# Input transposes, constant copies, one group of scores and the token mixer's share in another order

## The edit

Four things are reordered, in the list of fills and alike in the loops of TensorE, ScalarE and VectorE; no arithmetic is added or removed.

- `turn_x` of steps 0 and 1 goes from behind the channel mixer's pieces to the head of the step.
- ScalarE's four copies of constants go from step 0 to step 2 of the first phase, ahead of the drain of the first k product.
- The scores of group 12 (`scores_late`) go behind the q and k products and the channel pieces of their step.
- `mixed` starts with the products of wo and adds those of hn, after the wait for hn, at the end of the accumulation.

```diff
--- before.py
+++ after.py
@@ -887,6 +887,10 @@
         done = [max(turns_till(i) for i in range(k + 1)) for k in (j, j + 1)]
         return range(done[0], done[1])
 
+    def scores_late(n):
+
+        return n == PAIRU
+
     def late_turn(n):
 
         u = (n - PAIRU) // 2 - 2
@@ -912,7 +916,9 @@
         a, m = p, p - 1
         for j in range(NSTEP):
             n = j - ATT
-            if a < B and 0 <= n + 1 < NU:
+            if a < B:
+                fills += [("x", a, h, i) for h, i in x_fills(j)]
+            if a < B and 0 <= n + 1 < NU and not scores_late(n + 1):
                 fills.append(("s", a, n + 1))
             if a < B:
                 fills += [("qk", a, x, pair, h) for x, pair, h in qk_fills(j)]
@@ -923,7 +929,8 @@
                     if x % 2 and x // 2 % PPC == 0 and x // 2 > 0:
                         fills.append(("y", m, x // 2 // PPC - 1))
             if a < B:
-                fills += [("x", a, h, i) for h, i in x_fills(j)]
+                if 0 <= n + 1 < NU and scores_late(n + 1):
+                    fills.append(("s", a, n + 1))
                 if late_turn(n) is not None:
                     fills.append(("ot", a, late_turn(n)))
                 fills += [("v", a, w) for w in v_fills(j)]
@@ -1244,12 +1251,12 @@
 
             def mixed(a, h, i):
                 o = begin(("u", a, h, i))
-                freed(("h", a, 1))
                 freed(("ot", a, NBLK - 1))
                 cs, ts = slice(i * P, (i + 1) * P), slice(h * HALF, (h + 1) * HALF)
                 pairs = [p for k in range(2) for p in hi_lo(lambda n: wo[:, n, k, cs], lambda n: ots[:, 2 * n + k, ts])]
-                pairs += [(hn[:, k, cs], wt2[:, k, ts]) for k in range(2)]
-                product(o[:, 0:HALF], pairs).then_inc(full, 1)
+                product(o[:, 0:HALF], pairs, last=False)
+                freed(("h", a, 1))
+                product(o[:, 0:HALF], [(hn[:, k, cs], wt2[:, k, ts]) for k in range(2)], first=False).then_inc(full, 1)
 
             def channels_in(m, i):
                 c, q = i // PPC, i % PPC
@@ -1295,7 +1302,10 @@
                 a, m = p, p - 1
                 for j in range(NSTEP):
                     n = j - ATT
-                    if a < B and 0 <= n + 1 < NU:
+                    if a < B:
+                        for h, i in x_fills(j):
+                            turn_x(a, h, i)
+                    if a < B and 0 <= n + 1 < NU and not scores_late(n + 1):
                         scores(a, n + 1)
                     if a < B:
                         for x, pair, h in qk_fills(j):
@@ -1307,10 +1317,10 @@
                             if x % 2 and x // 2 > 0:
                                 channels_out(m, x // 2 - 1)
                     if a < B:
+                        if 0 <= n + 1 < NU and scores_late(n + 1):
+                            scores(a, n + 1)
                         if late_turn(n) is not None:
                             turn_attended(a, late_turn(n))
-                        for h, i in x_fills(j):
-                            turn_x(a, h, i)
                         for w in v_fills(j):
                             values(a, w)
                         if out_pair(n) is not None:
@@ -1390,13 +1400,16 @@
                 a, m = p, p - 1
                 for j in range(NSTEP):
                     n = j - ATT
-                    if p == 0 and j == 0:
+                    if p == 0 and j == 2:
                         act.wait_ge(consts_in, 3 * 16)
                         cp(kl[HD:P, :, :], ident[HD:P, 0:1].unsqueeze(2).to_broadcast([P - HD, 2, S]), ACT.Copy, scale=0.0).then_inc(cast, 1)
                         cp(negb[:, :], on[:, 4, 0:P], ACT.Copy).then_inc(cast, 1)
                         cp(identb[:, :], ident[:, :], ACT.Copy).then_inc(cast, 1)
                         cp(eyes[:, :], on[:, 0:3, :].rearrange("p a b -> p (a b)")[:, 0:DM + 2 * P], ACT.Copy).then_inc(cast, 1)
-                    if a < B and 0 <= n + 1 < NU:
+                    if a < B:
+                        for h, i in x_fills(j):
+                            turn_x(a, h, i)
+                    if a < B and 0 <= n + 1 < NU and not scores_late(n + 1):
                         exps(a, n + 1)
                     if a < B:
                         for x, pair, h in qk_fills(j):
@@ -1408,12 +1421,12 @@
                             if x % 2 and x // 2 % PPC == 0 and x // 2 > 0:
                                 channels_out(m, x // 2 // PPC - 1)
                     if a < B:
+                        if 0 <= n + 1 < NU and scores_late(n + 1):
+                            exps(a, n + 1)
                         if late_turn(n) is not None:
                             u = late_turn(n)
                             o = drain(("ot", a, u))[:, 0:2 * P].rearrange("p (k t) -> p k t", k=2)
                             cp(ots[:, 0:2, u * P:(u + 1) * P], o, ACT.Copy).then_inc(free_a, 1)
-                        for h, i in x_fills(j):
-                            turn_x(a, h, i)
                         for w in v_fills(j):
                             values(a, w)
                         if n == 2:
@@ -1558,13 +1574,13 @@
                             if x % 2 == 0 and x // 2 < PIECES:
                                 channels_in(m, x // 2)
                     if a < B:
+                        if 0 <= n + 1 < NU and scores_late(n + 1):
+                            maxes(a, n + 1)
                         if late_turn(n) is not None:
                             u = late_turn(n)
                             ts = slice(u * P, (u + 1) * P)
                             o = drain(("ot", a, u))[:, 0:2 * P].rearrange("p (k t) -> p k t", k=2)
                             v.tensor_tensor(ots[:, 2:4, ts], o, f(ots[:, 0:2, ts]), ALU.subtract).then_inc(free_v, 1)
-                        for h, i in x_fills(j):
-                            turn_x(a, h, i)
                         if n in (1, 2, 3):
                             gates(a, n - 1)
                         if back_pair(n) is not None:
```

## The program it belongs to

```python
def _moe_ref(x, w_gate, wq, wk, wv, wo):          # 4 experts of 64 channels, the best 2 per token
    ...
    for e in range(E):
        q = x @ wq[e]; k = x @ wk[e]; v = x @ wv[e]
        scores = causal(scale * (q @ k.transpose(0, 2, 1)))
        a = softmax(scores)
        ye = a @ v @ wo[e]
        out += gate_of_token(e) * ye
    ...
def _moe2_ref(x, w_tok1, w_tok2, w_ch1, w_ch2):
    xt = x.transpose(0, 2, 1)
    h = np.maximum(xt @ w_tok1, 0.0) @ w_tok2     # token mixer, hidden size 256
    u = x + h.transpose(0, 2, 1)
    h2 = np.maximum(u @ w_ch1, 0.0) @ w_ch2       # channel mixer, hidden size 1536
    return u + h2
```

## Baseline

| | before |
|---|---|
| median of 3 runs | 1218.65 us (1217.64 to 1219.72) |
| the profiled execution: its time / its span | 1218.34 us / 1216.6 us |
| TensorE matmuls (PE) busy | 1104.6 us, 91% |
| TensorE weight loads (PEld) busy | 975.5 us, 80% |
| VectorE (DVE) busy | 651.9 us, 54% |
| ScalarE (ACT) busy | 468.4 us, 39% |
| GpSimd (POOL) busy | 339.7 us, 28% |
| mean granted TensorE clock | 0.983 of full |
| middle phase, 675 to 814 us: PE busy | 133.18 of 139 us |
| first phase, 557 to 657 us: PE busy | 74.80 of 100 us |

### One profiled run, no edit

How to read it: one execution, slowest core, us unless ns; L and a number is a source line. 1 busy time by engine, 2 the same in 40 slices (tenths; PEclk the granted TensorE clock), 3 DMA queues, 4 the chain that set the end, 5 groups by cost and what they waited for, 6 DMA issues and landing times.

```text
span 1216.6 us, 29730 instructions
## 1 busy us (share of the span) xinstructions
PE 1104.6 (91%) x11950; PEld 975.5 (80%) x11950; DVE 651.9 (54%) x1756; ACT 468.4 (39%) x1380; POOL 339.7 (28%) x576
## 2 busy tenths in 40 slices
PE   2279999999999999996778999999999999999998
PEld 0168888888888888885656888988889889898898
DVE  8966767777676555544662454523545334554111
ACT  6143444444444322334552433423344333443211
POOL 6148749559495481100630000000000000000000
PEclk9988999999999999997899999999999999999999
DMA  8464373463643413232221000010000000000000
GB/s 196 134 142 111 89 178 88 118 174 96 161 117 82 121 46 88 58 94 83 70 75 40 1 12 1 12 51 1 1 12 12 24 28 1 12 12 1 11 12 22
DMA packets 101116, 78.65 MB, mean 65 GB/s; under 512 B 68108, under 2 KB 92676, under 8 KB 100980
## 3 DMA queue, kind: packets, MB, share of 16 engines
q1 hardware_dynamic: 100980, 76.76, 23.7%
HBM read 62.58 MB, written 14.16 MB: 63 GB/s over the span
## 4 chain that ended last, share of the span: by engine, by line
PE 43%; DVE 5%; ACT 4%; issue 1%; DMA 0%; SPq 0%; ACTq 0%; DVEq 0%
PE bank L1053 23%; PE ybank L1053 10%; PE bank L1214 3%; PE bank L1199 2%; DVE mx L1514 2%; PE sbank L1188 1%; ACT probs L1370 1%; PE sbank L1189 1%; PE ybank L1290 1%; DVE h L1533 1%; ACT h L1377 1%; DVE on L1527 1%; ACT qks L1353 1%; PE bank L1227 1%; DVE probs L1575 0%
## 5 line engine op out<-in xcount | busy, mean ns | idle before, releaser
L1053 PE MATMUL bank<-us,wc 128*128 128x256 f32 x1152 | 151.5, 284 | 0.0
L1533 DVE SCALAR_TENSOR_TENSOR h<-bank,h 128x512 fp32r<-128x512 f32 x72 | 49.8, 692 | 179.2 <-ACT h L1377 179.2
L1053 PE MATMUL ybank<-wc,h 128*128 128x320 f32 x864 | 144.4, 314 | 0.0
L1053 PEld LDWEIGHTS bank<-us,wc 128*128 128x128 f32 x1152 | 142.7, 189 | 1.6 <-issue 0.5
L1113 POOL CAST qks<-qks 64x384 fp32r<-64x384 f32 x24 | 12.1, 503 | 444.0 <-ACT qks L1353 443.5
L1053 PEld LDWEIGHTS ybank<-wc,h 128*128 128x128 f32 x864 | 129.0, 189 | 0.2
L1370 ACT ACTIVATE probs<-sbank,nm 128x128 f32<-128x128 f32 (+5 forms) x84 | 53.3, 635 | 128.0 <-DVE nm L1515 128.0
L747 DVE SCALAR_TENSOR_TENSOR stt<-cbank,total,bd 120x120 f32<-120x120 f32 (+1 forms) x198 | 66.5, 336 | 52.8 <-PE cbank L516 47.4
L387 POOL TENSOR_TENSOR invs<-invs,outer 128x31 f32<-128x31 f32 (+15 forms) x155 | 84.8, 547 | 12.1
L382 POOL TENSOR_TENSOR outer<-mats,invs 128x31 f32<-128x31 f32 (+15 forms) x155 | 79.9, 515 | 19.1 <-DMA invs<-in_eye 9.7
L1377 ACT ACTIVATE h<-bank 128x512 fp32r<-128x512 f32 x72 | 43.0, 597 | 107.4 <-PE bank L1053 105.7
(11 more groups left out here) (155 smaller groups left out, 2650.2 us busy)
## 6 DMA issues: line engine op xcount, KB each, us to landing
pack<-in_em SPq DMA_DIRECT2D x17, 720.0 KB, 6.6
rmask<-in_rz SPq DMA_DIRECT2D x60, 180.0 KB, 2.8
pack<-in_em SPq DMA_DIRECT2D x60, 120.0 KB, 2.4
decay<-in_wz SPq DMA_DIRECT2D x17, 255.0 KB, 4.1
vtok<-in_vn SPq DMA_DIRECT2D x6, 640.0 KB, 5.5
probs<-x_scratch SPq DMA_DIRECT2D x4, 960.0 KB, 5.4
out<-yst SPq DMA_DIRECT2D x24, 160.0 KB, 1.9
x_scratch<-ystage SPq DMA_DIRECT2D x60, 60.0 KB, 1.6
```

Source lines behind the costliest of these rows:

```text
L1053: m = nc.tensor.matmul(o, l, rr, start=first and n == 0, stop=last and n == len(pairs) - 1)
L1533: v.scalar_tensor_tensor(h2[:, i % 3, 1, :, :], o, 0.0, f(h2[:, i % 3, 0, :, :]), ALU.max, ALU.subtract)\
```

## Timing with the edit

Run time went down by 1.4%.

| | before | after |
|---|---|---|
| median, same series | 1219.18 us (1217.64 to 1220.53, 4 runs) | 1200.37 us (1196.76 to 1202.29, 4 runs) |
| ratio | | 0.9863, interval 0.9837 to 0.9888 |
| the profiled execution: time / span | 1218.34 / 1216.6 us | 1202.29 / 1200.2 us |
| mean granted clock of the profiled execution | 0.983 | 0.984 |
| PE matmuls busy | 1104.6 us | 1102.7 us |

The kernel became 1.37% faster, 18.8 us by the medians. The matmuls' busy time fell by only 1.9 us, so the gain is waits taken out of TensorE.

What follows compares the result with a forecast made beforehand. The prediction took the mixers to be bound by TensorE from about 556 us on; 2.8 + 6.3 + 2.6 = 11.7 us saved, less a little for new bank collisions, gave 1207.5 us, range 1204.0 to 1212.5.

Steps and rivals of the forecast that it cites:

- Heads of phases two to four: Start of phases two to four: hiding TensorE's waits for xts and q's bank saves net 2.1 us each, 6.3 us together.
- Head of the first phase: Start of the first phase: first scores move from 574.24 to about 571.4, held back by the constants' copies; 2.8 us saved.
- Token mixer: Token mixer's product: four TensorE waits of 0.64 us for hn go under the product of wo; 2.6 us saved.
- Late scores: Scores moved later in three phases: they hide 1.39 us, but the next scores wait for their exponential; counted as nothing.

## Review

### Why the prediction was wrong

The prediction said 1207.5 us, with a range from 1204.0 to 1212.5; the kernel took 1200.37 us. Its direction was right, and so was its main mechanism, that a wait taken out of TensorE shortens the kernel by about its own length. Its sum, 11.7 us, was too small, because it mis-sized one term and counted two as nothing, and its range was too narrow.

**The main cause of the gain** is the move of the input's transposes to the head of each phase. With this move alone the kernel took 1206.48 us where the kernel before took 1216.25 us, and the mixers were 9.3 us shorter, of the whole change's 15.5 us. Before, TensorE stood 2.15 us waiting for VectorE's split of the input and 0.75 us for a PSUM bank; afterwards it stood 0.19 us for the bank of the last mixed product and 0.43 us for the bank of a channel piece. That is 2.28 us less by the matmuls' rows, 2.25 us less by the rows of their weight loads (2.36 + 0.99 us against 0.43 + 0.67), and 2.25 us less in the length of a phase.

Step by step, with lengths taken from the start of one product to the start of the same product a phase later:

- **Heads of phases two to four, 2.1 us each: nearly right, in part by luck.** They gave 2.25 us each, 6.8 us. Both new waits, for the last mixed bank and for the channel piece's bank, came where they were forecast; the first was 0.19 us and not 0.4. The prediction placed the old wait of 0.75 us in two heads only and yet took it off three times; with two it would have been 5.55 us and not 6.3. The third is missing from the trace of before because that head ran at half clock; every head with the old order that ran at full clock has it.
- **Head of the first phase, 2.8 us: near in size, in part by luck.** The forecast was that the first scores start 2.8 us sooner, held back by ScalarE's copies of the constants, and that all of it is kept. The copies do hold them back: ScalarE drained the first k product only behind them, and TensorE waited 1.25 us before the first scores. Still they started 14.64 us after the first transpose, where it had been 18.12, so 3.5 us were won there. About 1 us was lost again later, and the phase gave 2.43 us. Half of that loss goes through one instruction of VectorE behind one of GpSimd, told below; the cause of the rest is open. A second profiled execution of the whole change had the first scores at the same 14.64 us and gave 2.90 us, so this size is good to about 0.5 us.
- **Token mixer, 2.6 us: mis-sized.** It gave 3.6 us. The prediction took the matmuls' wait of 0.64 us; the weight loads of the same instructions had waited 0.91 us. With only the product's order changed, the phases fell from 157.4 to 156.5 us. The Trainium skill (Perfetto Trace Analysis, "Tensor Engine Instruction (MATMUL, LD_WEIGHTS)") says that the profiler estimates a matmul's end, and does not observe it. By that rule the 0.64 us, which are counted from a modelled end, are the less certain of the two numbers, and the length of the phase agrees with the other.
- **Late scores, counted as nothing: wrong.** The forecast followed only the start of the next scores, and got that nearly right: a wait of 1.39 us became one of 1.35 us. It stopped one instruction too early. Behind those scores stands a q product that had waited 0.35 us for the channel piece's bank; with the channel piece earlier in the step, the bank was free. From a common mark in the step the q product starts 0.64 us sooner, three times: 1.9 us. With only this change, the one phase that ran at full clock was 0.68 us shorter.
- **The clock at the heads: left out.** In before's profiled execution TensorE's granted clock was 1.00 of full (2.4 GHz) from 989 to 991.6 us and 0.50 (1.2 GHz) from 991.7 to 995 us. It fell 1.2 us after the wait of 2.15 us had ended, within the q product, and that phase was 0.6 us longer than its neighbours. Over the five profiled executions with the old order at the head, 7 of 15 heads had such a stretch; over the three with the new order, none of 9. The affected phases were 0.6 to 1.2 us longer. So a phase head gave about 0.4 us more on average than the wait itself, and 0.6 us in all in this pair of traces. That the long wait brings the clock down is inferred from this count; no run changed the clock by itself.

The sum of what was measured is 6.8 + 2.4 + 3.6 + 1.9 + 0.6 = 15.3 us, against 15.46 us between the two traces. Against the forecast of 11.7 us the late scores bring 1.9 us more, the token mixer 1.0, the clock 0.6 and the later heads 0.5, and the first phase 0.4 less. As a check, the transposes alone gave 9.3 us in the mixers and the three other edits together 6.5 us, 15.8 us in all. A second measurement of the whole change, in another series, gave 1215.93 to 1200.86 us, 15.1 us, with the mixers 15.9 us shorter than in the first trace of before.

**The rest, from 15.5 to 18.8 us, is not the change's as far as these runs show.** 0.9 us of it stand in the recurrence of the two profiled executions. In eight profiled executions whose code up to there is the same, the recurrence ended between 550.56 and 558.92 us. The other 2.4 us lie between the medians and the profiled executions, and no trace of those runs says where. The runs of after with a mean clock of 0.988 and 0.990 had spans of 1196.7 and 1194.6 us, those with 0.984 had 1199.9 and 1200.2 us, so several microseconds between runs of one kernel go with the clock. The mixers' 15.5 us alone, taken from the 1218.65 us of before, give 1203.2 us, which is already under the range's lower bound of 1204.0; the scatter brought the rest, down to 1200.37 us. That the range was drawn from the terms alone, without this scatter, was the second error.

### What to carry to other kernels

When a wait is moved rather than removed, follow the order of the engine until the first instruction that starts at the same distance as before; a bank or a semaphore behind the moved wait may have become free meanwhile. Size a wait of TensorE by the row of its weight loads as well as by the matmuls' row, and check with the distance between two starts of one instruction in a repeated phase. Where a change is 1% and untouched code scatters by 8 us, read its size from such distances in the trace, and put the scatter into the range.

### What the runs showed of the hardware

**The scatter of the recurrence goes with TensorE's granted clock early in the kernel.** Busy time of PE, PEld, DVE, ACT and POOL, granted clock, DMA share and GB/s of 82 to 110 us, for the copies alone, for before, and for the token mixer's order alone; the code that runs there is the same in all three:

```profile
82.00:110.00 28.00, 26.09 (x387) 22.73 (x386) 20.25 (x59) 13.17 (x49) 19.95 (x37) 0.95 0.50 137
```

```profile
82.00:110.00 28.00, 25.60 (x316) 22.08 (x315) 17.67 (x51) 11.38 (x41) 17.59 (x34) 0.79 0.46 122
```

```profile
82.00:110.00 28.00, 25.06 (x305) 21.58 (x309) 16.83 (x48) 10.37 (x38) 17.29 (x34) 0.76 0.48 125
```

In these three the recurrence ended at 550.56, 556.24 and 558.92 us. PE is about equally busy in all of them and does 387, 316 or 305 matmuls. The other five executions lie in between: clocks of 0.97, 1.00, 0.83, 0.83 and 0.82, ends of 552.34, 554.11, 555.48, 555.24 and 555.30 us. The one at 1.00 had its half-clock stretch before 82 us. Over 60 to 115 us the eight clocks are 0.97, 0.97, 0.94, 0.91, 0.91, 0.88, 0.88 and 0.84, and the ends in the same order 550.56, 552.34, 554.11, 555.24, 555.48, 555.30, 556.24 and 558.92 us; from 115 to 545 us the clock is 1.00 in all of them. That the clock causes the scatter is inferred, as no run changed the clock by itself.

**A tiny VectorE instruction can wait out a large one of GpSimd.** In the first phase GpSimd splits the weights. Before:

```profile
602.65 1.29 POOL L1106 TENSOR_TENSOR wc<-wt,wc 128x512 fp32r<-128x512 f32 x1
...
603.64 0.32 DVE L1522 TENSOR_SCALAR rs<-sums 128x2 f32<-128x2 f32 x1
...
605.51 1.31 PE L1214 MATMUL bank<-probs,val 128*64 128x128 f32 x20
```

After:

```profile
599.15 1.29 POOL L1113 TENSOR_TENSOR wc<-wt,wc 128x512 fp32r<-128x512 f32 x1
...
599.64 0.82 DVE L1535 TENSOR_SCALAR rs<-sums 128x2 f32<-128x2 f32 x1
...
601.63 1.31 PE L1221 MATMUL bank<-probs,val 128*64 128x128 f32 x20 [0.26 <-DVE probs L1591]
```

The median of this instruction is 0.16 us over the 48 of the kernel before. In both traces it ends 0.02 us after GpSimd's instruction, and in after it began 0.50 us earlier within it. The product behind it waits 0.26 us, and with the scores of group 12 the lead of after over before, 0.9 us of which come from the recurrence, has shrunk from 4.0 to 3.5 us. The Trainium skill (SBUF — State Buffer, "SBUF: two separate sides") says that VectorE and GpSimd share a pair of ports as an exclusive lock: a VectorE instruction in a 2-port mode, or with two inputs in SBUF, and one of GpSimd exclude each other, and the later one is blocked for the whole of the earlier. The trace agrees with such a block, with the two ends 0.02 us apart; that this instruction ran in such a mode is not shown, and no run here took GpSimd's work away. How the two engines meet changes from one execution to the next: this instruction and the one of the same line before it took 0.82 and 0.17 us in this trace of after, and 0.44 and 0.91 us in the second execution of the same kernel.
